# Moving each step's second doubling products, and their copies, behind the dense layer's first tile

**Profiler page.** How to read it: one execution, slowest core, us unless ns; L and a number is a source line. 1 busy time by engine, 2 the same in 40 slices (tenths; PEclk the granted TensorE clock), 3 DMA queues, 4 the chain that set the end, 5 groups by cost and what they waited for, 6 DMA issues and landing times.

```text
span 2204.1 us, 58674 instructions
## 1 busy us (share of the span) xinstructions
PE 2115.0 (96%) x25270; PEld 1601.7 (73%) x25270; DVE 1596.3 (72%) x3313; ACT 1005.2 (46%) x1889; POOL 701.1 (32%) x636
## 2 busy tenths in 40 slices
PE   3699999999999989999999999999999999999999
PEld 2578888888888857776667777766677776666776
DVE  6977878777775357777777777777777777777666
ACT  3666666666665433344343333443433334434333
POOL 5133333333332412353321332332232232232112
PEclk9899999999999999999999999999999999999999
DMA  3311111110100200000000000000000000000000
GB/s 96 85 23 22 24 24 24 24 24 18 20 17 6 87 1 30 1 30 29 1 30 30 1 2 29 30 2 30 30 1 30 30 1 30 30 1 1 30 29 30
DMA packets 92834, 54.21 MB, mean 25 GB/s; under 512 B 75776, under 2 KB 89088, under 8 KB 92192
## 3 DMA queue, kind: packets, MB, share of 16 engines
q1 hardware_dynamic: 89712, 44.14, 7.2%
q10 hardware_dynamic: 2864, 6.30, 0.8%
HBM read 45.72 MB, written 4.72 MB: 23 GB/s over the span
## 4 chain that ended last, share of the span: by engine, by line
PE 83%; DVE 9%; POOL 4%; issue 2%; ACT 1%; DMA 0%; SPq 0%; DVEq 0%; POOLq 0%
PE pC L809 17%; PE pM L799 16%; PE pA L809 9%; PE pM L722 8%; PE pZ L799 8%; PE pP L799 8%; PE pM L708 4%; PE pX L809 4%; PE pP L530 2%; POOL norm L931 2%; DVE a L1332 1%; PE pX L553 1%; PE pC L502 1%; PE pZ L557 1%; DVE ad L1355 1%
## 5 line engine op out<-in xcount | busy, mean ns | idle before, releaser
L1018 POOL TENSOR_TENSOR mid<-s,mid 128x1024 f16<-128x1024 f32 x144 | 306.5, 2129 | 976.9 <-ACT mid L1241 976.8
L809 PE MATMUL pC<-wop,mid 128*128 128x192 f16 x4608 | 396.5, 246 | 0.0
L799 PE MATMUL pM<-x,wop 128*128 128x512 f16 x1728 | 388.6, 379 | 0.0
L809 PEld LDWEIGHTS pC<-wop,mid 128*128 128x128 f16 x4608 | 381.8, 98 | 0.0
L799 PEld LDWEIGHTS pM<-x,wop 128*128 128x128 f16 x1728 | 169.0, 98 | 203.7
L1230 ACT ACTIVATE h<-pP 128x512 f32<-128x512 f32 x96 | 57.3, 597 | 510.8 <-PE pP L799 510.8
L1241 ACT ACTIVATE mid<-s 128x1024 f16<-128x1024 f32 x192 | 203.0, 1057 | 145.7 <-DVE s L1628 144.1
L708 PE MATMUL pM<-x,mid 128*128 128x256 f16 x1728 | 209.8, 274 | 24.3 <-DVE g L1437 22.0
L952 POOL TENSOR_TENSOR mid<-g,mid 128x256 f16<-128x256 f32 x192 | 141.9, 745 | 268.3 <-ACT mid L1128 267.6
L809 PE MATMUL pA<-wop,mid 128*128 128x192 f16 x2304 | 207.7, 247 | 7.3 <-DVE mid L1606 7.3
L809 PEld LDWEIGHTS pA<-wop,mid 128*128 128x128 f16 x2304 | 193.4, 98 | 19.9 <-issue 6.1
(11 more groups left out here) (227 smaller groups left out, 3609.5 us busy)
## 6 DMA issues: line engine op xcount, KB each, us to landing
stage<-in_moe_w SPq DMA_DIRECT2D x15, 1536.0 KB, 6.8
k_in<-in_k SPq DMA_DIRECT2D x24, 192.0 KB, 3.4
x<-in_q SPq DMA_DIRECT2D x24, 192.0 KB, 2.7
v_in<-in_v SPq DMA_DIRECT2D x24, 192.0 KB, 2.7
out<-mid SPq DMA_DIRECT2D x12, 384.0 KB, 2.4
x<-in_moe_w_in ACTq DMA_DIRECT2D x1, 3072.0 KB, 11.4
x<-in_moe_w_out ACTq DMA_DIRECT2D x1, 3072.0 KB, 12.8
wop<-in_moe_w SPq DMA_DIRECT2D x1, 1536.0 KB, 10.1
```

Of the source, the lines that this page charges most:

```text
L799: ins = pe.matmul(dst[:, :], a, b, start=kd == 0 and m_ == 0, stop=kd == KD - 1 and m_ == 2)
L809: ins = pe.matmul(bank_[:, i * DH:(i + 1) * DH], a, b, start=start and i == 0 and j == js[0] and m_ == 0, stop=stop and i == 1 and j == js ...
L1018: nc.gpsimd.tensor_tensor(aop[:, 1, S1:, j, :], s32[:, g % 2, :, :], aop[:, 0, S1:, j, :], ALU.subtract).then_inc(s_s_lo, 1)
```

**Starting point.**

| what | value |
|---|---|
| time, median of three | 2206.8 us |
| the profiled execution: time, span | 2205.78 us, 2204.1 us |
| busy share of the span: TensorE matmuls, VectorE, ScalarE, GpSimd | 96%, 72%, 46%, 32% |
| 200 to 300 us: TensorE matmuls, VectorE, ScalarE, GpSimd | 97.34, 79.61, 60.29, 34.07 us |
| chain that ended last, by engine | PE 83%, DVE 9%, POOL 4%, issue 2%, ACT 1% |
| mean granted clock, share of full speed | 0.992 |

**Reference program.**

```python
k_n = k / (norm(k) + 1e-6)
for t in range(S):                                   # per batch and head
    y[t] = q[t] @ state
    state = state + beta[t] * outer(k_n[t], v[t] - k_n[t] @ state)
h = x @ w_in;  x2 = (h * sigmoid(h)) @ w_out         # 3072 x 384 -> 2048 -> 384
P = balance(exp(x2 @ w_gate))                        # 8 rounds, rows and columns
out = sum(P[:, e:e+1] * (relu(x2 @ w1[e]) @ w2[e]) for e in range(8))
```

**Change tried.** In each step TensorE does the first doubling product, the operation of unit n-2, then the dense layer's first tile (in odd periods its first three steps), and only then the second doubling products, followed by the rest of the dense work. ScalarE's copies of X and Z stand likewise behind the first tile's sigmoid and the high part of the g before it; its copy of p in step 0 moves behind that too. On VectorE only one copy (`bottom_z`, step 3) moves behind the first g. Nothing else is changed.

```diff
+        HEAD = (1, 3)
...
-            def doubling(s, x, e, l):
+            def doubling_first(s, x, e, l):
...
+            def doubling_second(s, e, l):
+
                 if l and s == 1:
                     double_xz(l, 4, None, 0)
                 if e and s == 2:
                     double_xz(e, 1, l, 4)
                 if l and s == 3:
                     double_xz(l, 5, e, 1)
                 if e and s == 4:
                     double_xz(e, 2, l, 5)
                 if l and s == 5:
                     merge_z(l, e)
                 if e and s == 6:
                     double_xz(e, 3, l, 0)
...
@@ TensorE, each step
-                    doubling(s, x, e, l)
+                    doubling_first(s, x, e, l)
                     if d and s == 0:
                         solve(d)
...
-                    mlp(part, s)
+                    mlp(part, s, slice(0, HEAD[part.second] if part else 0))
+                    doubling_second(s, e, l)
+                    mlp(part, s, slice(HEAD[part.second] if part else 0, None))
...
@@ ScalarE, each step
-                    copies(s, e, l)
                     if x and s == 1:
                         high_k(x)
                     if d and s == 0:
                         copy_w0(d)
-                        high_p(d)
...
                     if l and s == 6:
                         right_side(l)
+                    mlp(part, s, slice(0, 1))
+                    copies(s, e, l)
+                    if d and s == 0:
+                        high_p(d)
                     if x and s == 4:
                         high_a(x)
-                    mlp(part, s)
+                    mlp(part, s, slice(1, None))
...
@@ VectorE, each step
-                    if l and s == 3:
-                        bottom_z(l)
...
                     mlp(part, s, slice(0, 1))
+                    if l and s == 3:
+                        bottom_z(l)
```

More of the change, by code:

```diff
@@ L590, in doubling @@
                     double_p(e, 1, l, 4)
+                if l and s == 2:
+                    double_p(l, 5, e, 1)
+                if e and s == 3:
+                    double_p(e, 2, l, 5)
+                if l and s == 4:
+                    merge_u(l, e)
+                if e and s == 5:
+                    double_p(e, 3, l, LEV)
+                if x and s == 6:
+                    double_p(x, 0, e, 3)
+            def doubling_second(s, e, l):
                 if l and s == 1:
                     double_xz(l, 4, None, 0)
-                if l and s == 2:
-                    double_p(l, 5, e, 1)
                 if e and s == 2:
                     double_xz(e, 1, l, 4)
-                if e and s == 3:
-                    double_p(e, 2, l, 5)
                 if l and s == 3:
                     double_xz(l, 5, e, 1)
-                if l and s == 4:
-                    merge_u(l, e)
                 if e and s == 4:
                     double_xz(e, 2, l, 5)
-                if e and s == 5:
-                    double_p(e, 3, l, LEV)
                 if l and s == 5:
                     merge_z(l, e)
-                if x and s == 6:
-                    double_p(x, 0, e, 3)
                 if e and s == 6:
@@ L690, in _, with mlp @@
             wout = [wf[1][:, a, :].rearrange("p (f d) -> p f d", f=FT1) for a in range(2)]
-            def mlp(part, gap):
+            def mlp(part, gap, which):
                 if part is None:
@@ L696, in mlp @@
                 if not part.second:
-                    for f in tiles(gap):
+                    for f in tiles(gap)[which]:
                         if f == 0:
@@ L711, in mlp @@
                 else:
-                    for step in steps(gap):
+                    for step in steps(gap)[which]:
                         m_, f = divmod(step, FT1)
@@ L1128, in high_g, with mlp @@
                 nc.scalar.activation(g_hi[:, f, :], g32[:, f % GR, :], ACT.Copy).then_inc(s_ghi_ready, 1)
-            def mlp(part, s):
+            def mlp(part, s, which):
                 if part is None:
@@ L1134, in mlp @@
                 if not part.second:
-                    for f in tiles(s):
+                    for f in tiles(s)[which]:
                         act.wait_ge(s_l1_done, n * FT1 + f + 1)
@@ L1140, in mlp @@
                             high_g(part, f - 1)
-                elif s == 0:
+                elif s == 0 and which.start == 0:
                     high_g(part, FT1 - 1)
```

**Effect.** The edit cost 0.89% of the run time.

The changed kernel takes 2225.3 us (median of four runs, 2225.06 to 2225.89) against 2205.9 us for the kernel before beside it: a ratio of 1.0089, with a 95% interval of 1.0077 to 1.0101. It is slower by 19.5 us.

A forecast was written before the change was run, and what follows sets the result against it. Odd periods were taken as bound by TensorE without a gap, even ones by a chain through ScalarE, GpSimd and VectorE. 2206.8 + 13 + 3 = 2223 us; predicted 2221 us, range 2204 to 2236 us.

The forecast's parts named there:

- Odd periods, 13 us: Odd periods, TensorE: ten periods with six separations of the 64x64 pair, 0.22 us each, all on the chain: 13 us slower.
- Even periods, some 3 us: Even periods: ScalarE's changed order and VectorE's later low part of p cost 0.2 to 0.4 us each, some 3 us.
- ScalarE's copy of p behind the first sigmoid: Even periods: first sigmoid precedes the 1.05 us copy of p, so VectorE's low part of p starts about 0.35 us later.
- slack on TensorE swallows most of the separations: Even periods: TensorE's 18.6 us of visible waits for VectorE's gate product were to absorb most separations of the 64x64 pair.
- The second sigmoid pushed back in the last step: Even periods, last step: ScalarE's two copies delay the second sigmoid, counted within the 0.2 to 0.4 us per period.
- X lands in time for the next product: ScalarE's later copies of X still land before the next step's product needs them, with little to spare.
- The way to a faster kernel: Even periods: 1.5 us less waiting each, with separations costing half, gives about 2198 us; faster by over 0.2%: chance 0.15.

**Why the prediction was right.**

The forecast was 2221 us, with a sum of 2223 us from a kernel of 2206.8 us: 13 us in the odd periods, 3 us in the even ones. Measured were 2225.3 us. **The main cause** is that the pair of 64x64 products, taken from behind the other 64x64 product and put between two stretches of 128-row matmuls, costs TensorE a gap on each side: 0.37 instead of 0.25 us for the sixteen products, and 0.11 us more for the dense matmuls, which are now in two pieces. An odd period, in which TensorE never waits for another engine, went from 27.75 to 29.21 us. With TensorE's old order put back in these periods alone they took 27.74 us and the kernel 2212.1 us, 13.2 us less; with five more such separations in each of them, and nothing waiting, 30.31 us and 2237.9 us.

The Trainium skill, "TensorEngine Tiling (Array Packing)", in "Tiling Modes" under "Key Properties", says that a change of tiling mode, unlike a change of tile, drains TensorE. The trace fits this: 0.21 us without a weight load stand ahead of the loads for X at each of 84 places where they now follow 128-row ones, and 0.5 us in all stood there where they followed other 64x64 loads.

Point by point:

- **Odd periods, 13 us (ten periods, six separations of the pair in each, 0.22 us).** Right. Step by step the six cost 0.22 to 0.31 us, 1.46 us a period; the separations that were added to test it cost 0.22 us each. The ten periods have lost 14.4 us.
- **Even periods, some 3 us (0.2 to 0.4 us each).** Right in size: 0.27 us in each of the eight full ones, and 3.5 us in all with those at both ends, of which one lost 0.94 us (why was not taken apart). The reason is right in part, so the size is partly luck. ScalarE's copy of p behind the first sigmoid was to make VectorE's low part of p 0.35 us late; it came 0.27 us late. But with that copy put back in its place an even period fell by 0.11 us only. The step that slack on TensorE swallows most of the separations leaves out two of them: those of steps 1 and 2 stand ahead of the dense tile whose sigmoid and gate product GpSimd takes up just before its power of the norms; the tile came 0.44 us late, and with the copy of p back the power still started 0.17 us late. This is read from the timeline. The second sigmoid pushed back in the last step cost nothing that shows: from GpSimd's power to the next solution 18.37 us pass, before 18.39 us.
- **X lands in time for the next product.** Right: the changed kernel's waits have no line in which a product waits for X. The margin is small: with TensorE's order put back in all periods and ScalarE's copies left late, products waited for X and an even period took 31.39 us.
- **The way to a faster kernel** (VectorE's waits shrink, and the bank that TensorE waits for comes free sooner). The waits did shrink, TensorE's from 14.3 to 9.1 us between 200 and 700 us, but the period is not shorter for it, since its length runs through GpSimd's power of the norms, which started 0.29 us later.
- **Not forecast:** 2.3 us before the dense layer begins. The third unit's solution starts at 112.61 instead of 110.31 us. TensorE's order does not make it alone: with that put back in all periods the start was 112.44 us. Nor does the granted clock from 30 to 90 us: it was 0.91 and 0.73 in the two slices of 30 us, before 1.00 and 0.87, but with the copy of p put back 1.00 and 0.87 too, and the start was 112.89 us. In the six kernels that were tried beside the changed one it lay between 112.44 and 114.39 us. Whether ScalarE's and VectorE's order, the clock from 90 us on (0.62 instead of 0.73) or something else makes it stays open.

So the forecast's two terms held, each somewhat low (14.4 and 3.5 us for 13 and 3), and the 2.3 us that it did not have make up the rest of the 20 us by which the last solution starts later.

**What to carry to other kernels.**

64x64 matmuls belong next to each other: where TensorE never waits, each group of them that was set apart between 128-row matmuls cost some 0.22 us here, so count the groups, not only the matmuls, before moving one. A wait that shrinks is no gain unless the chain runs through it: here a third of TensorE's waits in the even periods went, and the periods grew. And a copy that is moved on one engine has to move with its product on the other, or the next product may wait for it: here that made an even period 31.39 us long.

**What was not expected of the hardware.**

Where a late result costs was not where it was looked for. With TensorE's old order in the odd periods, making ScalarE's copies there 1.15 us later left steps 1 and 2 of a period at their length, 3.84 us for step 1, and showed up in the fourth and above all in the last step, where the copy stands behind two other operations of ScalarE in a fixed order: TensorE stood 0.6 us there. The two sides of a 64x64 group cost about the same: 0.12 us more for its own sixteen matmuls and 0.11 us more for the 128-row ones behind it.
